# Moving one sigmoid and one weight piece on ScalarE, and one mask on GpSimd, in the start of an attention and two-layer kernel

## The diff under test

On ScalarE the sigmoid of the second block's gate stood between the copies of the two turned chunks and now stands behind the second. The eighth weight piece, which ScalarE did behind the second copy, is now done behind the step `("hidden", 0, 0)`. On GpSimd the step `("scores", 2)` was followed by the pieces 4, 5 and 6 and then by the mask of chunk 3; now it is followed by the pieces 4 and 5, the mask, and piece 6. (Pieces are numbered from 0; 4, 5 and 6 are the second quarter of `w_in`, 7 the second quarter of `w_out`.)

```diff
@@ first_plan
-            ("finish", 1, 0), ("finish", 1, 1), ("turn", 0), ("decays",), ("sigmoid", 1), ("turn", 1), ("late", 1)]
+            ("finish", 1, 0), ("finish", 1, 1), ("turn", 0), ("decays",), ("turn", 1), ("sigmoid", 1), ("late", 1)]
@@
-ACT_PIECES = {("gate", 1, 1): (0, 3), ("exps", 1): (3, 7), ("turn", 1): (7, 8), ("hidden", 0, 1): (8, 9),
+ACT_PIECES = {("gate", 1, 1): (0, 3), ("exps", 1): (3, 7), ("hidden", 0, 0): (7, 8), ("hidden", 0, 1): (8, 9),
@@
-POOL_PIECES = {("prepare", 0): (0, 3), ("late", 1): (3, 4), ("scores", 2): (4, 7), ("scores", 3): (7, 11),
+POOL_PIECES = {("prepare", 0): (0, 3), ("late", 1): (3, 4), ("scores", 2): (4, 6), ("scores", 3): (7, 11),
                ("scores", 4): (11, 15), ("prepare", 5): (15, 16)}
+
+BEHIND_MASK = {3: (6, 7)}
@@ GpSimd, attention(step), kind == "prepare"
                         pool.wait_ge(u_loaded[c], 16 * ((ch - ON_PE) // SLOTS + 1))
                         mask(ch)
+                        for n in range(*BEHIND_MASK.get(ch, (0,))):
+                            low_piece(pool, n, w_split)
```

## What the kernel has to compute

```python
def _attn_ref(q, k, v, i_gate, f_gate, o_gate):      # (4, 8, 768, 40)
    for t in range(S):
        m_new = np.maximum(f_gate[:, :, t] + m, i_gate[:, :, t])
        f_stab = np.exp(f_gate[:, :, t] + m - m_new)
        i_stab = np.exp(i_gate[:, :, t] - m_new)
        C = f_stab * C + i_stab * np.einsum('bhd,bhe->bhde', vt, kt)
        n = f_stab * n + i_stab * kt
        h_tilde = np.einsum('bhde,bhe->bhd', C, qt)
        denom = np.maximum(np.abs(nq), 1.0)           # nq = sum of n * qt
        o = 1.0 / (1.0 + np.exp(-o_gate[:, :, t]))
        y[:, :, t] = o * h_tilde / denom

x = y as 3072 tokens x 320
h = x @ w_in                                          # 320 x 2048
x = (np.maximum(h, 0) + alpha * np.minimum(h, 0)) @ w_out
h = np.maximum(np.maximum(x @ w1, x @ w2), x @ w3)    # 320 x 768 each
return h @ w_out2
```

## Where the time went without the edit

| what | value |
|---|---|
| time, median of 3 runs | 748.95 us (747.39 to 749.24) |
| the profiled execution's own time | 748.46 us |
| its span, first to last instruction | 746.7 us |
| PE busy | 737.6 us (99%) |
| DVE busy | 455.0 us (61%) |
| ACT busy | 306.9 us (41%) |
| POOL busy | 175.4 us (23%) |
| mean granted TensorE clock | 0.998 |
| chain that ended last | PE 90%, DVE 4%, POOL 2%, issue 2%, ACT 2%, DMA 1% |

### Its profile

How to read it: one execution, slowest core, us unless ns; L and a number is a source line. 1 busy time by engine, 2 the same in 40 slices (tenths; PEclk the granted TensorE clock), 3 DMA queues, 4 the chain that set the end, 5 groups by cost and what they waited for, 6 DMA issues and landing times.

```text
span 746.7 us, 11542 instructions
## 1 busy us (share of the span) xinstructions
PE 737.6 (99%) x4430; PEld 652.4 (87%) x4430; DVE 455.0 (61%) x774; ACT 306.9 (41%) x646; POOL 175.4 (23%) x201
## 2 busy tenths in 40 slices
PE   8899999999999999999999999999999999999998
PEld 6899999999988888888888888888888888888886
DVE  7787787799778868776877548633242424324232
ACT  6675744645564446444643446311212112121211
POOL 6697154164243324332431000000000000000000
PEclk9999999999999999999999999999999999999999
DMA  9973322423223213221200270030202002000101
GB/s 237 287 206 110 120 67 66 124 71 98 96 86 105 75 39 119 92 87 35 67 2 0 103 218 0 1 120 2 77 1 77 1 1 78 1 35 1 36 1 35
DMA packets 30407, 55.66 MB, mean 75 GB/s; under 512 B 3176, under 2 KB 19024, under 8 KB 29968
## 3 DMA queue, kind: packets, MB, share of 16 engines
q1 hardware_dynamic: 29888, 54.49, 23.8%
q10 hardware_dynamic: 464, 0.43, 0.2%
HBM read 46.96 MB, written 7.95 MB: 74 GB/s over the span
## 4 chain that ended last, share of the span: by engine, by line
PE 90%; DVE 4%; POOL 2%; issue 2%; ACT 2%; DMA 1%; SPq 0%; DVEq 0%; ACTq 0%; POOLq 0%
PE bank L794 26%; PE bank L757 22%; PE bank L680 6%; PE bank L772 6%; PE bank L774 5%; PE bank L773 5%; PE bank L809 3%; PE bank L810 3%; PE bank L811 3%; PE bank L776 3%; PE bank L777 3%; PE bank L688 2%; PE bank L696 1%; PE bank L718 1%; PE bank L730 1%
## 5 line engine op out<-in xcount | busy, mean ns | idle before, releaser
L757 PE MATMUL bank<-x_split,w_hi 128*128 128x512 f32 (+2 forms) x560 | 167.4, 366 | 2.0 <-ACT x_split L898 2.0
L757 PE MATMUL bank<-x_split,w_lo 128*128 128x512 f32 (+2 forms) x336 | 120.1, 360 | 0.0
L940 ACT ACTIVATE g_full<-bank 128x512 f32<-128x512 f32 (+2 forms) x112 | 59.8, 534 | 135.4 <-PE bank L757 134.4
L757 PEld LDWEIGHTS bank<-x_split,w_hi 128*128 128x128 f32 x560 | 102.6, 189 | 14.5 <-ACT x_split L898 2.2
L1184 DVE SCALAR_TENSOR_TENSOR g_full<-g_full,beta,bank 128x512 f32<-128x512 f32 (+2 forms) x112 | 74.6, 666 | 40.7 <-ACT g_full L940 40.1
L1165 DVE TENSOR_TENSOR g_lo<-g_full,g_hi 128x512 fp32r<-128x512 f32 (+2 forms) x112 | 79.5, 710 | 32.5 <-ACT g_hi L949 31.7
L1205 DVE TENSOR_TENSOR best<-bank,first_of_max 128x512 f32<-128x512 f32 x36 | 24.9, 692 | 102.5 <-PE bank L794 76.1
L772 PE MATMUL bank<-g_hi,wproj 128*128 128x512 f32 (+2 forms) x224 | 83.9, 374 | 0.8 <-DVE g_lo L1165 0.8
L949 ACT ACTIVATE g_hi<-g_full 128x512 fp32r<-128x512 f32 (+2 forms) x112 | 63.1, 564 | 48.1 <-DVE g_full L1184 47.9
L774 PE MATMUL bank<-g_hi,wproj 128*128 128x512 f32 (+2 forms) x224 | 80.5, 359 | 0.0
L773 PE MATMUL bank<-g_lo,wproj 128*128 128x512 f32 (+2 forms) x224 | 80.3, 358 | 0.0
(11 more groups left out here) (135 smaller groups left out, 1379.7 us busy)
## 6 DMA issues: line engine op xcount, KB each, us to landing
u_bcast<-u_scratch SPq DMA_DIRECT2D x21, 512.0 KB, 3.9
kv<-in_kv SPq DMA_DIRECT2D x24, 324.0 KB, 3.0
q_t<-in_q_t SPq DMA_DIRECT2D x24, 180.0 KB
k_t<-in_k_t SPq DMA_DIRECT2D x72, 60.0 KB
out<-final SPq DMA_DIRECT2D x5, 640.0 KB, 3.8
wproj_raw<-in_w_out SPq DMA_DIRECT2D x4, 640.0 KB, 11.1
o_gate<-in_o_gate SPq DMA_DIRECT2D x4, 640.0 KB, 4.5
w_raw<-in_w_max SPq DMA_DIRECT2D x2, 1152.0 KB, 6.4
```

What stands on the lines that cost most here:

```text
L757: ins = pe.matmul(ps[:, 0:cols], w[:, a, f], xs[:, x, 0:cols], start=(m == 0), stop=(m == 7))
L940: act.activation(gf[:, n % GF_SLOTS, 0:cols], hid[j % HID_BANKS][:, 0:cols], ACT.Relu, scale=-1.0).then_inc(neg_done, 1)
```

## On the chip

Change in run time: -0.26%.

The changed kernel took 746.46 us (median of 9 executions, 745.81 to 747.97) where the kernel before took 748.85 us in the same comparison (747.39 to 750.15). The ratio is 0.9974, with a 95% interval of 0.9962 to 0.9985: faster by 0.26%, some 2 us. The ratio is an estimate over all executions and not the quotient of the medians, which is 0.9968; the means are 1.97 us apart. The profiled execution took 746.66 us, with a span of 744.9 us against 746.7.

A forecast was written before the change was run, and what follows sets the result against it. TensorE was taken to bound the kernel nearly throughout. A shorter wait (net 1.6 us) and recovered clock (1.7 us) give up to 3.3 us, capped by the mask at 2.8; about 2.7 us off gives 746.2 us, between 744.9 and 748.2.

The forecast's parts named there:

- within 0.3%: Outcome case for the whole kernel: time within 0.3% of the kernel before; chance 0.36.
- the gain over 0.3%: Outcome case for the whole kernel: faster by over 0.3%; chance 0.60.
- TensorE's wait for the second copy, 2.02 us, goes: Ahead of the first hidden matmul: the copy into x_split begins about 27.0 us instead of 29.21; net 1.6 us.
- a pause of 0.4 us in that step: Middle of the first hidden step: TensorE pauses some 0.4 us, as VectorE's low part follows only around 28.9 us.
- the sigmoid behind the copy delays nothing: ScalarE: the moved sigmoid ends near 29.7 us, just when the first hidden step is done.
- The clock comes back, worth 1.7 us to TensorE: TensorE, 30 to 36 us: granted clock of 0.72 costs 1.7 us; most returns without the long idle time.
- up to 3.3 us ahead: TensorE's lead from the shorter wait and the recovered clock together, before the mask matters: up to 3.3 us.
- The mask is the cap, at a gain of 2.8 us: GpSimd's mask ends near 37.3 us instead of 39.22, so the exponentials begin up to 2.8 us earlier.
- let GpSimd run 0.4 us sooner: Ahead of the mask: GpSimd's work starts some 0.4 us sooner, besides one piece of 1.46 us moved behind the mask.
- The other side, 750.3 us: Way to a slower kernel: pieces 6 and 7 come late, TensorE stops anew, its clock falls; about 750.3 us.
- What lasts to the end: Rest of the kernel: TensorE bounds it, so time won at the start should last if no other engine turns short.

The follow-up runs named there:

- the trace with 15 matmuls: Kernel before with the mask moved ahead of the third piece on GpSimd, and 15 idle matmuls in TensorE's 2.02 us wait: 748.25 us, ratio 0.9999.

## Review

### Why the prediction came out right, and which of its terms was too large

The prediction was 746.2 us, 2.7 us less than before, and the changed kernel measured 746.46 us against 748.85 (ratio 0.9974, interval 0.9962 to 0.9985). The range held, but the sum was too large, by 0.3 to 0.8 us: the medians are 2.39 us apart, the profiled executions 2.25, and the ratio makes it 1.95. By the ratio the outcome was "within 0.3%", to which the prediction had given 0.36, and not the gain over 0.3% that it held likelier. The main cause of the gain is that ScalarE begins the exponentials of the fourth chunk 2.23 us sooner (11.37 us behind the second chunk's transposes instead of 13.60), and the end of the span came 2.25 us sooner. It takes both halves of the change, since the exponentials wait for two things: moving only the sigmoid and the weight piece on ScalarE measured 0.9993 of the time before (0.9984 to 1.0002), moving only the mask on GpSimd 1.0 (0.999 to 1.0009), and both together 0.9974.

**TensorE's wait for the second copy, 2.02 us, goes.** Right. It starts the first hidden step at 28.09 us instead of 29.74, though all in that execution ran 0.45 us later. The prediction had a pause of 0.4 us in that step, for VectorE's low part of the same chunk, and the trace shows 0.61. That the sigmoid behind the copy delays nothing was right too: it ended as ScalarE had to drain the first hidden step.

**The clock comes back, worth 1.7 us to TensorE.** Right in kind, and shown by itself. The granted clock from 30 to 36 us was 0.72 before (a stretch of it at 1.2 GHz) and is 1.00 (2.4 GHz) now; what the engine did before it fell was to wait idle for 2.02 us. The 16 matmuls of the third chunk's scores, behind the first hidden step, took 3.35 us before and 1.95 now, in the two traces in that order:

```profile
31.08 3.35 PE L680 MATMUL bank<-q_t,k_t 120*128 120x128 f32 x16
```

```profile
30.01 1.95 PE L682 MATMUL bank<-q_t,k_t 120*128 120x128 f32 x16
```

Wait and clock together were to put TensorE up to 3.3 us ahead, and its third hidden step was drained 3.14 us sooner. With the mask moved and 8 idle matmuls put into that wait, so that it was as long but not idle, the clock stayed at 1.00 and the kernel measured 0.9986 of the time before (0.9976 to 0.9995), where the mask alone measured 1.0. Even with the mask alone the clock was kept in three executions of eleven, and these took 746.83 to 747.12 us where the other eight took 747.97 to 749.28. In the profiled executions the filled wait brought the exponentials from 13.46 to 12.14 us behind the transposes, 1.3 of the 2.2 us that the whole change gains; the shorter wait brings the rest, as far as the mask lets it. The Trainium skill says in "TensorE: Matmul & The Clock Gate", section "Part 1: The HAM clock gate", that the throttled state is the default and activity is what releases it. The filled wait agrees with that (1.00 from 30 to 36 us). In the trace with 15 matmuls, though, the clock stood at 0.50 from 24 to 26 us, and TensorE had been idle for only 0.29 us since 16 us.

**The mask is the cap, at a gain of 2.8 us.** The mechanism was right, its size is the term that was off. With only the ScalarE half changed TensorE was just as far ahead, but ScalarE waited 2.28 us for the mask and of the gain 0.07% was left, within the noise. With the clock kept by the 8 idle matmuls and the mask left in its place, ScalarE waited 0.94 us for it, and the kernel measured 0.9999. In the changed kernel itself it still waits 0.92 us. But the prediction had the mask end near 37.3 us, and it ended at 38.32. Of that 1.0 us, 0.45 is the later start of that execution: counted from the transposes the mask came 1.35 us sooner (11.33 instead of 12.68), where 1.86 was forecast. The half microsecond left is two terms. The prediction let GpSimd run 0.4 us sooner, but the step ahead of the pieces, its second weighting of the state by the decays, came only 0.16 us sooner (6.13 us behind the transposes against 6.29). And it counted each weight operation at 4.38 / 6 = 0.73 us, but the four ahead of the mask took 3.26 us, 0.81 each. VectorE was busy for all of that stretch, which it had not been before, but its busy share alone doesn't account for it: with the mask moved and idle matmuls in TensorE's wait the same four operations took 2.99 and 3.00 us, 0.75 each, beside a VectorE just as busy. What differed in the traces is what VectorE ran there: two instructions with both inputs in SBUF and the end of a third beside the operations of 0.81 us, one beside those of 0.75. The Trainium skill, in "SBUF — State Buffer", section "SBUF: two separate sides", describes a port pair that VectorE and GpSimd hold in turn for a whole instruction, VectorE's with two inputs in SBUF among them. The two durations agree with it in direction, though no run here changed VectorE's work by itself, so this cause is not shown.

**The data of the mask did not enter the prediction.** It took the mask's start to be free to move to about 36 us. In the changed kernel that was so: the data had landed at about 34.7 us, and the mask, which started at 37.03, had only the two pieces ahead of it to wait for. But the landing isn't a fixed time. In the eight traces it lies between 33.5 and 36.8 us. It bound the mask in the latest of these alone, that of the kernel with the mask ahead of all three pieces: GpSimd was ready at 34.2 us there and stood idle for 2.70 us.

**The other side, 750.3 us.** It named piece 6 landing late for the fifth hidden step, and piece 7 delaying the first high part. Piece 7 delayed nothing in the changed kernel: ScalarE was done with it at 31.93 us and still waited 0.36 us for VectorE ahead of that high part. Piece 6 was just in time, and its margin was next to nothing: it ended at 39.73 us, and the fifth hidden step, which needs it, began at 39.78, with no wait of note:

```profile
39.78 0.39 PE L759 MATMUL bank<-x_split,w_hi 128*128 128x256 f32 x1
```

With all three pieces behind the mask TensorE waited 2.18 us for the last of them, and that kernel measured 0.9985 (0.9975 to 0.9996), though its exponentials began half a microsecond earlier. Its profiled execution is one of the slower six of eleven; the other five took 745.99 to 746.58 us, as eight of the nine of the changed kernel did (745.81 to 746.70). The clock did not fall behind that wait of 2.18 us: it was granted at 1.00 from 42 to 54 us.

**What lasts to the end.** The prediction held that a lead won here is kept to the end, as TensorE bounds the rest. In seven of the eight profiled executions, the kernel before among them, the end of the span moved as the start of those exponentials did, to within 0.35 us, over some 700 us of further work.

What stays open: whether the 0.9 us that ScalarE still waits can be had. The data was there, so in an execution like the profiled one the order of one piece, mask, two pieces should let the mask end some 1.6 us sooner and piece 6 no later (an estimate: two pieces took 3.26 us); where the data lands at 36.8 us, little would be gained. It wasn't tried. Nor was the sigmoid moved without the eighth piece. And the spread of the kernel before is explained by the clock only in part: of its 54 executions beside the experiments the 17 with a mean clock of 0.999 or more took 747.27 to 748.16 us, but of the 37 others 13 did too.

### What to carry to other kernels

Where two engines meet in one step, the step starts with the later of them; find both times before pricing either, since here each half of the change alone was worth nothing clear of the noise and the two together 0.26%. Price an idle wait of TensorE with what the clock may cost behind it: here a wait of 2.02 us was followed by a stretch whose granted clock lost another 1.7, and filling the wait gave 1.3 of it back. It is a risk and not a rule, for another wait of 2.18 us cost no clock at all. When a step on GpSimd is moved ahead, look up when its data lands, in more than one execution, and when the work that it displaces is needed: here the piece behind the mask was ready only as TensorE came to need it. And where the executions of a kernel fall into groups, find out which of them the trace is from before reading it.

### What the runs showed of the hardware

- Idle matmuls in a wait keep the clock. With them the mean granted clock was 0.999 or 1.000 in nearly all executions compared (10 of 10, 10 of 11, 10 of 11 for the three kernels that had them), and without, with the mask alone moved, in 3 of 11. The kernel before had one of 0.998 or less in 37 of the 54 executions that ran beside the experiments.
- An idle wait of TensorE need not lower the clock. In the changed kernel with the mask ahead of all three pieces it waited 2.18 us ahead of 42.39 us, and the clock was 1.00 in every window from 40 to 50 us.
- The clock can also fall with no long wait ahead of it. In the profiled execution with 15 matmuls it was at 0.75 from 22 to 24 us and at 0.50, 1.2 GHz, from 24 to 26, though TensorE had been busy for all but 0.29 us since 16 us. The windows of that trace:

```profile
16.00:18.00 2.00, 1.71 (x15) 1.54 (x15) 1.97 (x6) 2.00 (x5) 1.28 (x2) 1.00 1.08 228
...
22.00:24.00 2.00, 2.00 (x18) 2.00 (x18) 1.86 (x6) 0.15 (x1) 0.75 (x2) 0.75 1.08 378
24.00:26.00 2.00, 2.00 (x13) 1.94 (x13) 1.74 (x8) 0.51 (x2) 0.00 (x0) 0.50 1.06 279
```

- The same transfer lands at different times. That of the mask's data, 512 KB, took 8.9 to 11.7 us from issue to landing in the eight traces, and it was issued between 24.0 and 26.3 us.
- A matmul of a 128x128 fp32 tile by another is two instructions in the trace (8 show as x16, in 1.95 us; 15 as x30, in 3.51 us).
